# Other first fillers on TensorE: eight products of 512 columns and ten rounds of four 32-row tiles

**Profiler page.** The page is one execution under the profiler, slowest core; times in us unless marked ns, Lnnn a source line. Parts: engine busy times, 40 slices in busy tenths (PEclk is TensorE's granted clock), DMA queues, the critical chain, the costliest instruction groups (busy, mean ns, idle before and its releaser), DMA issues.

```text
span 1123.1 us, 25560 instructions
## 1 busy us (share of the span) xinstructions
PE 1118.8 (100%) x9939; PEld 932.8 (83%) x9939; DVE 720.8 (64%) x879; ACT 670.9 (60%) x723; POOL 2.9 (0%) x9
## 2 busy tenths in 40 slices
PE   9999999999999999999999999999999999999999
PEld 8988888888888888888888888888888888888888
DVE  7885684856858467584665947658475684845433
ACT  6864756656565555665556565565664656656574
POOL 1000000000000000000000000000000000000000
PEclk9999999999999999999999999999999999999999
DMA  6510101010010100101001010010100101000001
GB/s 196 155 64 15 46 8 46 14 49 14 6 43 14 49 14 8 43 12 49 14 11 44 9 49 14 13 44 7 48 14 24 36 6 46 14 14 13 3 4 27
DMA packets 79232, 36.48 MB, mean 32 GB/s; under 512 B 58156, under 2 KB 75948, under 8 KB 79080
## 3 DMA queue, kind: packets, MB, share of 16 engines
q1 hardware_dynamic: 78458, 35.45, 11.9%
q10 hardware_dynamic: 750, 0.70, 0.2%
HBM read 24.30 MB, written 6.29 MB: 27 GB/s over the span
## 4 chain that ended last, share of the span: by engine, by line
PE 99%; DVE 0%; DMA 0%; issue 0%; ACT 0%; DVEq 0%; SPq 0%
PE hidden L1014 40%; PE acc L1033 20%; PE acc L1025 20%; PE acc L1029 10%; PE hidden L1018 5%; PE acc L1100 1%; PE hidden L1089 1%; PE acc L1141 1%; PE acc L947 0%; PE hidden L882 0%; DMA probs<-weight_gen 0%; PE acc L1169 0%; PE hidden L1093 0%; PE hidden L891 0%; DVE attn L324 0%; PE hidden L956 0%
## 5 line engine op out<-in xcount | busy, mean ns | idle before, releaser
L1014 PE MATMUL hidden<-xin,win 64*128 64x512 f32 x3968 | 682.5, 386 | 0.1
L1025 PE MATMUL acc<-g_hi,wout 64*128 64x512 f32 x1984 | 528.9, 386 | 0.0
L1014 PEld LDWEIGHTS hidden<-xin,win 64*128 64x128 f32 x3968 | 462.4, 184 | 77.3 <-issue 0.4
L728 DVE TENSOR_TENSOR g_lo<-gate,g_hi 128x1024 fp32r<-128x1024 f32 x255 | 312.4, 1225 | 229.9 <-ACT g_hi L558 224.9
L1025 PEld LDWEIGHTS acc<-g_hi,wout 64*128 64x128 f32 x1984 | 365.0, 184 | 38.3
L1033 PE MATMUL acc<-g_lo,wout 64*128 64x512 f32 x992 | 304.3, 386 | 0.0
L1029 PE MATMUL acc<-g_lo,wout 64*128 64x512 f32 x992 | 304.2, 386 | 0.0
L1033 PE MATMUL acc<-g_hi,wout 64*128 64x512 f32 x992 | 303.9, 386 | 0.0
L541 ACT ACTIVATE first<-hidden 128x1024 f32<-128x1024 f32 x128 | 131.5, 1027 | 199.4 <-PE hidden L1014 198.6
L554 ACT ACTIVATE gate<-hidden 128x1024 f32<-128x1024 f32 x128 | 131.2, 1025 | 184.6 <-PE hidden L1014 172.2
L1029 PEld LDWEIGHTS acc<-g_lo,wout 64*128 64x128 f32 x992 | 182.4, 184 | 19.6 <-DVE g_lo L728 0.6
(11 more groups left out here) (114 smaller groups left out, 431.6 us busy)
## 6 DMA issues: line engine op xcount, KB each, us to landing
window<-x SPq DMA_DIRECT2D x14, 960.0 KB, 4.9
out<-work SPq DMA_DIRECT2D x360, 16.0 KB, 1.4
raw<-term SPq DMA_DIRECT2D x336, 16.0 KB, 1.8
work<-moe_w_out SPq DMA_DIRECT2D x8, 384.0 KB, 3.9
probs<-weight_gen SPq DMA_DIRECT2D x1, 1568.0 KB, 11.0
work<-moe_w_in SPq DMA_DIRECT2D x3, 512.0 KB, 5.1
work<-moe_w_in SPq DMA_DIRECT2D x5, 256.0 KB, 4.5
work<-moe_w_in SPq DMA_DIRECT2D x7, 128.0 KB, 4.3
```

The costliest lines, as they stand in the source:

```text
L728: nc.vector.tensor_tensor(g_lo[:, s.k, :], gate[:, s.k, :], g_hi[:, s.k, :], ALU.subtract).then_inc(g_ready, 1)
L1014: return nc.tensor.matmul(hidden[:, s.k, chunk, :], w[rows, wi, odd if place else even], xt[rows, xi, :], start=start, stop=stop)
L1025: return nc.tensor.matmul(acc[b.acc][:, 0, :], wo[rows, 2 * b.j + c, wcols], g_hi[rows, b.k, c * N:(c + 1) * N], start=start, stop=False)
```

**Old kernel.**

| | before |
|---|---|
| time, median of 3 runs | 1124.53 us (1124.46 to 1124.61) |
| span of the profiled execution | 1123.1 us |
| PE (TensorE matmul) busy | 1118.8 us, 100% |
| PEld (weight load) busy | 932.8 us, 83% |
| DVE (VectorE) busy | 720.8 us, 64% |
| ACT (ScalarE) busy | 670.9 us, 60% |
| mean granted TensorE clock | 1.000 |

**Task.**

```python
w = softmax(weight_gen, axis=-1)                    # (2, 4096, 8, 7)
x_unf = x_pad[:, arange(S)[:, None] + arange(7)]    # x with 6 zero rows ahead
x = einsum('bshk,bskhg->bshg', w, x_unf)            # -> (8192, 192)
h = x @ moe_w_in;  x = maximum(h, 0)**2 @ moe_w_out           # 192 -> 2048 -> 192
h = x @ moe2_w_in; out = (h * sigmoid(1.702*h)) @ moe2_w_out  # 192 -> 2048 -> 192
```

**Patch.** The thirteen 128-column products of the tile of ones are replaced by `wake(COLD, WARM)`: eight products of 128 rows and 512 columns, into four banks of `hidden` in turn, and then ten rounds of four products of 32 rows and 512 columns, each in another row group of the array and another bank. The ones are no longer a 128x128 float32 tile of their own. They lie in the second half of `g_lo`, 512 columns wide and read as float32r; VectorE fills four times as many of them. `FILL` goes from one to two, and its products are float32r too.

```diff
-WARM = 13
-FILL = 1
+COLD = 8
+WARM = 10
+FILL = 2
...
-        ones = sb("ones", [P, P])
+        ones = g_lo[:, 1, 0:N]
...
-            nc.vector.memset(ones[:], 1.0).then_inc(ones_in, 1)
+            nc.vector.memset(ones.bitcast(F32), 1.0).then_inc(ones_in, 1)
...
             def keep_warm(count):
                 for _ in range(count):
-                    nc.tensor.matmul(hidden[:, 0, 0, 0:P], ones[:], ones[:], start=True, stop=True)
+                    nc.tensor.matmul(hidden[:, 0, 0, 0:P], ones[:, 0:P], ones[:, 0:P], start=True, stop=True)
+
+            def wake(whole, quarters):
+                for m in range(whole):
+                    nc.tensor.matmul(hidden[:, m % 2, m // 2 % 2, :], ones[:, 0:P], ones[:], start=True, stop=True)
+                for _ in range(quarters):
+                    for r in range(4):
+                        rows = slice(QUAD * r, QUAD * r + QUAD)
+                        nc.tensor.matmul(hidden[:, r // 2, r % 2, :], ones[rows, 0:P], ones[rows, :], start=True,
+                                         stop=True, tile_position=(QUAD * r, 0))
...
             pe.wait_ge(ones_in, 1)
-            keep_warm(WARM)
+            wake(COLD, WARM)
```

**Effect.** The edit hardly moved the run time (+0.24%).

The kernel became slower: 1127.33 us (median of 18 runs, 1126.46 to 1128.13) against 1124.61 us (18 runs, 1124.41 to 1124.96). The ratio is 1.0024, with a 95% interval of 1.0017 to 1.0031. That is 2.7 us, and the forecast was 0.3.

The account below looks back on a forecast made before the run. TensorE was taken to bound the kernel, busy 1118.8 of 1123.1 us. A late start of 0.2 to 0.9 us, partly absorbed, gave plus 0.3 us: 1124.8 us, between 1124.0 and 1126.3.

Parts of the forecast that it names:

- The change leaves every product of the rounds alone, so it can act only before about 14 us.: Whole kernel: the rounds' products stay the same, so any effect lies in the opening, before about 14 us.
- The late start: Opening: fillers end at 7.1 to 7.8 us instead of 6.29, terms ready at 6.93; delay 0.2 to 0.9 us.
- two levels: TensorE's fillers in the opening: 512 columns take about 0.45 us at the lower level, about 0.225 at the higher.
- Part of it is absorbed by waits behind it.: Behind the late start: waits take up part of the 0.2 to 0.9 us delay, leaving plus 0.3 us.
- No row shows time that stronger fillers could win back.: Real products: they already run at TensorE's higher level, so stronger fillers gain nothing; chance of faster 0.04.
- The strongest case for slower: Filler rounds: 32-row tiles overlap only in twos, ending near 9.4 us, delay 2.5 us, 1127.0 us; slower had chance 0.08.

Follow-up runs that it names:

- tiny17: Kernel before with eleven of its thirteen fillers, then 17 products of 8x8 elements, 60 instructions longer ahead of the loop: 1127.31 us, ratio 1.0029.
- tiny19: Kernel before with eleven of its thirteen fillers, then 19 products of 8x8 elements: 1124.63 us, ratio 0.9999.
- nohint: Changed kernel with the hint on the loop's branch back left out: 1125.76 us, ratio 1.0009 against the kernel before.
- c18w2: Changed kernel with eighteen whole-array products and two rounds of tiles, a program as long as before: 1126.18 us, ratio 1.0011 against the kernel before.

**Why the prediction was wrong.**

The forecast was 1124.8 us with a range up to 1126.3, and 0.88 for no change; measured were 1127.33 us, 0.24% slower. The main cause is one that the forecast didn't hold at all: a pause of TensorE at the end of the loop, 1.0 ms behind the edit, which adds 1.65 us to the path in the profile. The rest, about 1 us, is put down to the late opening that the forecast had, undersized.

- **"The change leaves every product of the rounds alone, so it can act only before about 14 us."** This is the step that failed. The products are the same, but 44 more instructions stand ahead of the loop, so everything behind them lies 44 instructions further on in the program. In both kernels an instruction transfer of 16,384 bytes starts 1.1 to 1.3 us behind the last branch back (1028.62 us before, 1028.95 after). Before the change TensorE worked on through it, with no step over 0.22 us between two of its records from the branch to 1036 us; after it no product started from 1030.0 to 1031.6 us, and the first instruction behind the pause came 3.9 us behind the branch. With the light fillers of before, two of them fewer, and tiny products that bring the program to the same 44 instructions more, the kernel took 1126.29 us, with the same pause ahead of the same product: 1.5 us for the placement alone. With 60 more the pause was 2.7 us and the time 1127.31 (1127.16 in its five runs at the full granted clock); with 68 it was gone, and the time 1124.63. That placement makes the pause is shown by these times; that TensorE had run out of instructions and waited for the next block is the author's inference from the times of the transfers, and no run shows what a transfer holds.
- **What brings the pause about**, besides the placement, is the hint on the branch back. With only this hint left out, the changed kernel took 1125.76 us, 1.6 us less, and had no pause; one more block was fetched in the first pass, at 121.85 us, the next only when the loop was left, at 1028.88 us, and TensorE ran on without a gap (no step over 0.22 us between its records up to 1036 us). That the one more was the block behind the loop, still at hand 900 us later, is inferred. This was tried for two placements of the loop; that the hint is never needed is not shown. The transfers of 16,384 bytes come 251 instruction records apart in the mean of six steps behind the loop. A pass has 1298 instruction records, more than five such steps, and yet from the first branch back to the last no such transfer is recorded; the pause came on leaving the loop, straight on.
- **The late start, put at 0.2 to 0.9 us.** The mechanism was right: the first transposes came at 7.61 us instead of 6.93, 0.68 us late in the profile. The fill of ones took 0.48 us (forecast 0.3 to 0.6), the eight products ended near 5.1 us (4.9), the ten rounds near 7.6 (7.1 to 7.8). The forecast's two levels, 0.45 us for 512 columns and then 0.225, were its reading of the distances between records; no run shows what sets them. Measured were 0.427 us and 0.225 us, with the granted clock at 1.00 in both stretches.
- **"Part of it is absorbed by waits behind it."** It was not. The real products started 0.65 us late, the 0.05 us less coming from the shorter filler between, and with eighteen whole-array products and two rounds, where the transposes started 1.8 us late, they started 1.78 us late. The same forecast had said that TensorE has little rate in hand in the transposes, at 0.110 us each, and should have carried this through to the sum: 0.5 to 0.7 us instead of 0.3. Over many runs the term is larger still. The changed kernel without its pause took 1.0 us more than the kernel before (1125.76 against 1124.77). Its profile, of its fastest run (1125.01 us), shows real products 0.58 us late; that the other runs lose more in the same place fits the spread but is not shown.
- **"No row shows time that stronger fillers could win back."** Right. With 512-column whole-array products the pace doubled at 4.4 to 6.3 us in the profiles, with the old fillers at 4.3 to 5.7 us or later, so the stronger ones did not bring the higher level sooner, and from the first transposes on the old kernel already ran at it (0.110 us for a transpose of 128 columns, against 0.213 us for an early filler record of 128).
- **The strongest case for slower, tiles that overlap only in twos, 1127.0 us.** Its time was nearly the measured one, by chance; its mechanism was wrong. The four products of a round start within 0.02 us of each other, and a round takes 0.225 us once the pace is up.

The sum as it stands: 1.0 us for the opening and 1.5 us for the pause give 2.5, and 2.7 was measured. The first term is the changed kernel without the hint against the one before, the second the kernel of light fillers against the one before, so the two are measured apart from each other. Taking the pause as the changed kernel against itself without the hint (1127.33 less 1125.76, 1.6 us) checks nothing, since the same time stands in both terms.

**What to carry to other kernels.**

An edit ahead of a hardware loop shifts all the code behind it, so count the instructions it adds, and look at the engine's idle time just behind the last branch before giving an odd microsecond to the edit itself. Here a pause of 2.7 us there, ended by "issue", with instruction fetches beside it, belonged to placement and was gone with 8 instructions more (`tiny17` to `tiny19`); one of 1.6 us was gone without the hint on the branch back, where all passes ran without fetches (`nohint`). Fillers that stand in for missing data should end, even at their slower pace (0.427 us for 512 columns here), before the first real operand is ready: with those of `c18w2`, which ran on past it, the first real products came 1.78 us late.

**What the runs showed of the hardware.**

Leaving the loop cost up to 2.7 us at one placement (`tiny17`) and nothing with 8 instructions more (`tiny19`). Over the length of the program what the pause adds to the path rose from 0.64 us (28 instructions more than before) to 1.65 (44) and 2.7 (60), and fell to nothing at 68; whether this repeats in longer programs was not run. The loop has 1216 recorded products and weight loads a pass, 1298 records with those of other kinds, and ran fourteen passes with no instruction transfer on queue 8 from the first branch back to the last.

The moment at which TensorE's pace doubled (512 columns in 0.427 us, then in 0.225) moved between executions of kernels with the same first eight products, which all started at 1.47 us: 4.4 to 5.5 us in most profiles, not before 6.2 in one and 6.3 in another. The traces show that it moves, and cannot show why. It fits the spread. Kernels with the float32r fillers, without the pause, whose fillers reach to 6.6 us or beyond spread over 1.1 to 1.3 us from run to run. The old fillers would, by estimate, end by 6.8 us even at the lower level throughout (26 steps of 0.213 us, the distance of their early records, from about 1.2 us), ahead of the first transposes at 6.93 us, and kernels with them and without a pause spread over 0.3 to 0.9 us. That this is the cause was argued and only in part shown.
